# Values spread over all partitions, an earlier third turn, and block 0's loads held longer

### What is the reference?

```python
for c in range(nc):                      # 24 chunks of 32 queries, in each of 4 x 8 heads
    k_full = concat([mem_k, k[c_start - 16 : c_end + 8]])      # 64 keys, clipped at the ends
    scores = scale * (q_c @ k_full.T)
    a = exp(scores - max(scores)); a = a / (sum(a) + 1e-9)
    out[c] = a @ v_full
x = out as (3072, 512)
h = x @ w_in                             # 512 -> 2048
y = (h * cos(h)) @ w_out                 # 2048 -> 512
z = max(y @ w1, y @ w2, y @ w3)          # 512 -> 768
result = z @ w_out2                      # 768 -> 512
```

### What does the change do?

Three things change. A load of values is still two transfers of 256 KB, but each now fills all 128 partitions for one half of the columns, where before each filled 64 partitions for all columns. SyncE's queue holds the loads of block 1's first keys (tiles 3 and 4) and of the weight tiles behind 0 and 1 until the third values are done, not the second, and weight tile 2 goes ahead of those keys. On TensorE the turn of the third probabilities goes ahead of the second values, the fill ahead of it is twice as wide, and the fill between the second and third values is gone.

```diff
@@ load_v
-                for half in range(2):
-                    sp.dma_start(vals_at(n)[head_rows(half), :].rearrange("p (r x) -> p r x", r=2),
-                                 v_in[n, :, :].rearrange("(r p) (o x) -> o p r x", r=2, o=2)[half, :, :, :])\
-                      .then_inc(v_sem(n)[0], 16)
+                for r in range(2):
+                    sp.dma_start(vals_at(n)[:, 512 * r:512 * r + 512],
+                                 v_in[n, head_rows(r), :].rearrange("p (o x) -> o p x", o=2)).then_inc(v_sem(n)[0], 16)
@@ SyncE's queue
             load_wi(0)
             load_v(2)
             load_wi(1)
-            sp.wait_ge(pv_done, 2)
+            sp.wait_ge(pv_done, 3)
+            load_wi(2)
             load_qk(NSUB)
             load_qk(NSUB + 1)
-            for f in range(2, 6):
+            for f in range(3, 6):
                 load_wi(f)
             load_qk(NSUB + 2)
             for f in range(6, 12):
@@ TensorE's opening
             values(0)
             fill(7, 2)
             turn_probs(1)
-            fill(6, 2)
+            fill(6, 4)
+            turn_probs(2)
             values(1)
-            turn_probs(2)
-            fill(7, 2)
             values(2)
             fill(7, 2)
             for t in range(NBLK):
```

### What did one profiled run look like?

The page is one execution under the profiler, slowest core; times in us unless marked ns, Lnnn a source line. Parts: engine busy times, 40 slices in busy tenths (PEclk is TensorE's granted clock), DMA queues, the critical chain, the costliest instruction groups (busy, mean ns, idle before and its releaser), DMA issues.

```text
span 944.8 us, 21207 instructions
## 1 busy us (share of the span) xinstructions
PE 934.0 (99%) x9008; PEld 915.8 (97%) x9008; DVE 682.5 (72%) x945; ACT 510.0 (54%) x681; POOL 185.3 (20%) x207
## 2 busy tenths in 40 slices
PE   7999999999999999999999999999999999999998
PEld 4999999999999999999999999999999999999998
DVE  4767676686766789899989899757446347678771
ACT  3788797877978984343343345443224224344541
POOL 0021112122121211001000003931000002657720
PEclk9999999999999999999999999999999999999999
DMA  7992556455553443444454343331120201335522
GB/s 247 295 322 109 173 173 223 146 190 183 193 188 123 163 159 121 134 134 157 143 191 136 123 132 102 114 123 57 63 105 34 101 34 56 123 101 202 182 108 78
DMA packets 59166, 135.59 MB, mean 144 GB/s; under 512 B 5568, under 2 KB 15296, under 8 KB 59072
## 3 DMA queue, kind: packets, MB, share of 16 engines
q1 hardware_dynamic: 48704, 98.58, 32.2%
q0 software_dynamic: 10368, 35.66, 10.4%
HBM read 87.03 MB, written 47.19 MB: 142 GB/s over the span
## 4 chain that ended last, share of the span: by engine, by line
PE 89%; DVE 6%; DMA 2%; ACT 1%; issue 1%; SPq 0%; DVEq 0%; ACTq 0%
PE ps L640 28%; PE ps L642 27%; PE ps L641 27%; PE ps L682 3%; DVE units L1245 3%; PE ps L654 2%; PE ps L665 1%; ACT units L947 1%; DVE units L1270 1%; DVE work L1231 1%; DMA work<-v_in 1%; DMA work<-g_dram 0%; DMA work<-qk_in 0%; DVE units L1225 0%; DVE work L1229 0%
## 5 line engine op out<-in xcount | busy, mean ns | idle before, releaser
L640 PE MATMUL ps<-units 128*128 128x384 f32 (+1 forms) x1936 | 603.5, 312 | 1.5 <-DVE units L1245 1.2
L642 PE MATMUL ps<-units 128*128 128x384 f32 (+1 forms) x1936 | 599.8, 310 | 0.0
L641 PE MATMUL ps<-units 128*128 128x384 f32 (+1 forms) x1936 | 599.7, 310 | 0.0
L640 PEld LDWEIGHTS ps<-units 128*128 128x128 f32 x1936 | 367.3, 190 | 4.0 <-DVE units L1245 1.6
L641 PEld LDWEIGHTS ps<-units 128*128 128x128 f32 x1936 | 367.4, 190 | 0.0
L642 PEld LDWEIGHTS ps<-units 128*128 128x128 f32 x1936 | 367.3, 190 | 0.0
L947 ACT CAST units<-work 128x1024 fp32r<-128x1024 f32 x96 | 85.8, 939 | 121.0 <-DVE work L1231 113.8
L1097 ACT COPY work<-ps 128x384 f32<-128x384 f32 (+1 forms) x144 | 63.5, 454 | 146.2 <-PE ps L642 144.9
L1245 DVE TENSOR_TENSOR units<-work,units 128x1024 fp32r<-128x1024 f32 x96 | 101.5, 1099 | 8.7 <-ACT units L947 8.7
L537 POOL DMA_DIRECT2D g_dram<-work x64 | 46.7, 729 | 293.5 <-DVE work L1208 293.5
L1203 DVE SCALAR_TENSOR_TENSOR work<-work 128x768 f32<-128x768 f32 x64 | 61.1, 954 | 41.5 <-ACT work L922 41.5
(11 more groups left out here) (92 smaller groups left out, 772.8 us busy)
## 6 DMA issues: line engine op xcount, KB each, us to landing
g_dram<-work POOLq DMA_DIRECT2D x64, 384.0 KB, 3.8
work<-g_dram SPq DMA_DIRECT2D x48, 512.0 KB, 3.8
work<-qk_in SPq DMA_DIRECT2D x18, 768.0 KB, 6.5
work<-w_in POOLq DMA_DIRECT2D x40, 256.0 KB, 3.5
h_dram<-work SPq DMA_DIRECT2D x24, 384.0 KB, 2.9
work<-h_dram SPq DMA_DIRECT2D x18, 512.0 KB, 4.1
work<-y_dram SPq DMA_DIRECT2D x8, 768.0 KB, 6.2
out<-work SPq DMA_DIRECT2D x22, 256.0 KB, 2.3
```

What stands on the lines that cost most here:

```text
L640: pe.matmul(o, wh, mh, start=start, stop=False, skip_group_check=onto)
L641: pe.matmul(o, wh, ml, start=False, stop=False, skip_group_check=onto)
L642: return pe.matmul(o, wl, mh, start=False, stop=stop, skip_group_check=onto)
```

### How fast was the old version?

| | |
|---|---|
| median of 3 runs | 948.71 us (945.69 to 949.81) |
| profiled execution, its own time | 946.61 us |
| span of that execution | 944.8 us |
| TensorE busy, products | 934.0 us, 99% |
| TensorE busy, weight loads | 915.8 us, 97% |
| VectorE busy | 682.5 us, 72% |
| ScalarE busy | 510.0 us, 54% |
| GpSimd busy | 185.3 us, 20% |
| DMA mean | 144 GB/s |

### What was expected?

TensorE, 99% busy from block 0's hidden tiles on, was taken as the bound, so opening savings reach the end. Of 3 to 4.5 us offered, late loads take about 2; 2 remain: 946.6 us, range 943.5 to 949.5.

### Did it help?

Change in run time: +16.2%.

The changed kernel took 1100.36 us (median of 4 runs, 1099.25 to 1101.53) beside 947.2 us (4 runs) of the kernel before: the ratio is 1.1618, with a 95% interval of 1.1576 to 1.166. The forecast was 946.6 us.

The account below looks back on a forecast made before the run.

Parts of the forecast that it names:

- Over all partitions the first values should come about 1 us sooner: Opening: v pieces filling 64 partitions were read as causing the low DMA rate; filling all brings first values about 1 us sooner.
- What the prediction offered: Opening: third values near 18 instead of 21, hidden tile near 20, clock perhaps recovering; 3 to 4.5 us in all.
- The loads held until the third values: Block 0: loads held to about 19 land near 27, wanted near 25, so TensorE waits about 2 us.
- 2 us were to remain: Whole kernel: gain left after block 0's loads take back most of the opening's saving; the third key tile may take more.
- The worst case of the forecast: Opening: idle before third values stays until about 20.5, loads start near 22, second key tile 1.5 us late; ends at 950.3.
- The range: Whole kernel: 943.5 to 949.5 us, likeliest 946.6; chance 0.04 of slower, 0.79 of within 0.5%.

### Why was the prediction wrong?

The kernel became 16% slower, 1100.36 us where 947.2 was the time before and 946.6 the forecast. **The main cause is the new form of the transfers of values (v): alone on the DMA engines they move 51 GB/s at a share of 0.13, where 2 of 16 are 0.125.** Their source is read as 2 x 64 rows, with the two halves of the columns outermost. Put alone into the kernel before, this form took 1099.61 us; the whole rest of the change without it took 952.33 us.

- **"Over all partitions the first values should come about 1 us sooner": this step failed.** They came 7 us later (20.85 for 13.70). The step took the partitions of the destination for what sets the rate, and never asked how the transfer is divided among the DMA engines. With v alone on them they moved 51 GB/s at a busy share of 0.13 (2/16 is 0.125). With v laid out anew in DRAM and read with an outermost count of 4 the numbers were 98 GB/s and 0.26, and the kernel took 986.53 us; with 128 outermost it took 947.46 us. So a sixteenth of the share went with about 25 GB/s in either of the narrow forms (51/2 and 98/4). While v and two weight tiles were moved, the kernel before showed 252 GB/s and a share of 1.03, the form with 128 outermost 326 GB/s and 0.95. The small packets fit it: 5568 before, with a count of 64, and with 128; 4896 with a count of 2, which is 14 fewer for each of 48 v transfers; and 4993 with a count of 4, which but for one packet is 12 fewer for each.

  That the outermost count of the source sets how many engines share a transfer is a reading of these numbers, for counts of 2 and 4. The destination's outermost count was 128 in both, so what it does was not shown. The traces do not say which engines a packet used. With several v transfers queued in the changed kernel the share stayed at 0.13 (from 12 to 20 us), so it did not rise with the number of transfers under way.

- **The loss does not end with the opening.** A block of 384 tokens loads 1.57 MB of v; at 51 GB/s that is 31 us. The block's keys are 2.36 MB and its stored products 3.15 MB; a sixteenth of these, 0.34 MB, takes 14 us more at the 25 GB/s of above, if it goes over the same engines as v. That is an estimate of 45 us, whose condition no trace shows, and a block lasted 40.8 us before. In fact it took 62 us: TensorE's wait for v at 212.62 us came again at 274.68. In those 62.1 us TensorE was busy for 45.6, waited 9.06 us for keys, whose loads are issued behind v in one queue, and 7.38 us for v. That last pair of v transfers was issued at 259.6, when its buffer was free, and landed 15 us later. Over the whole kernel TensorE waited 73.1 us for values and 45.1 for keys.

- **The clock took its part.** TensorE's busy time rose from 934.0 to 966.6 us for the same work. In the stretch from 31 to 42 us, where it worked 1.93 us, its granted clock was 0.50. Behind the long waits of the opening (the attention of the first three tiles, ahead of all hidden tiles) the values products took 1.93 to 2.04 us each, where they took 1.14 to 1.42 before.

- **What the prediction offered was there, with the right form.** With v laid out so that 128 rows are outermost on both sides, the first values came 1.0 us sooner than before, the third at 18.61 us (forecast: near 18) and the first product with w_in (hidden tile) at 20.54 (near 20), and the granted clock from 22 to 28 us was 1.00 instead of 0.74. The loads held until the third values took back 1.9 us in two waits for keys (forecast: about 2). But that kernel took 947.46 us, ratio 1.0 (0.9984 to 1.0016), where 2 us were to remain. A term was missing: an idle time of 2.08 us within the values of block 1, with a granted clock of 0.67 from 52 to 56 us, behind it. Across these the kernel went from 1.5 us ahead of the one before to 1.6 us behind, in the two profiled executions.

- **The new order alone was a loss.** With the old form of the v transfers it took 952.33 us, 0.4% more (1.0024 to 1.0051). The third v landed at 18.7 us, no sooner than before (18.5), and behind its landing TensorE stood idle for another 1.6 us with no semaphore named; the clock from 22 to 28 us was 0.59 instead of 0.74, and an idle time of 3.44 us stood in the values of block 1 instead of 0.96. Whether the held loads or the earlier turn does it was not tried.

- **The worst case of the forecast was far too small.** It had the idle time ahead of the third values last until 20.5 us and ended at 950.3. The third values came at 42.74. The range left no room for a transfer form that fails, though the form was the one part of the change with no row of its own behind it.

### What carries over to other kernels?

Before the bytes and the partitions of a new transfer are costed, read the outermost count of its source's access pattern. With a destination of 128 partitions each time, two gave 51 GB/s here, four gave 98, and 128 gave 326 with two weight tiles among the v transfers. The sign of it in these traces was a DMA share of 0.13 (two) and 0.26 (four) while TensorE waited for v, together with fewer small packets (4896 and 4993 for 5568) and single v issues that held the queue for up to 11.4 and 10.9 us (1.4 before). If source and destination count their halves in a different order, try the data laid out in DRAM in the destination's order: with 128 outermost on both sides it took the kernel here from 1100.36 to 947.46 us.

### What did the runs show of the hardware that was not expected?

- The queue that issued the v transfers of the new form was held up behind them. The issue of one 256 KB weight tile held SyncE's queue for 4.97 us behind a v transfer, and single v issues took up to 11.4 us, where in the kernel before the median was 0.6 and the longest 1.4. The weight tiles stood behind v in it while the DMA share was 0.13.
- The form that fills 128 partitions with 128 outermost on both sides moved faster than the one that fills 64, with rows of 2 KB in both: from 12 to 16 us 326 GB/s at a DMA share of 0.95, against 260 at 1.05 in the kernel before. The two kernels with the new order and one form each took 947.46 and 952.33 us. The place of v in DRAM and the outermost count (128 for 64) differed as well, so that the partitions make the difference is the author's guess and not shown.
- TensorE stood idle with no semaphore named, in the opening of the kernel before for 1.93 us and within the values of block 1 for 2.08 and 3.44 us in two of the runs. Each time one packet of the instruction queue (16 KB, about 1.1 us) had been moved shortly before it went on: from 18.04 us before it resumed at 20.50, from 49.37 before 51.86, from 52.67 before 55.17. The packet's end lay 1.4 us ahead in all three, and again ahead of the third values at 20.35 in the kernel with the new order alone (moved from 17.72). So the idle times look like waits for instructions, which is the author's guess: it was not tested, and the kernel before has 71 such packets and only 4 idle times of TensorE with no cause named (3.3 us in all).
